# Reordered weight loads, a later wait for x's low part, and scatter before gather in a top-1 mixture of experts

## The chip, the cores and the metric

The kernel runs on one core of one Trainium2 chip. The metric is device time in microseconds of a whole execution. The core's engines are TensorE (PE in the rows; its weight loads PEld), VectorE (DVE), ScalarE (ACT), GpSimd (POOL) and SyncE (SP), which here issues the plain DMAs; GpSimd issues the indirect ones.

## The reference

Attention with a compressive memory gives a row of 512 values for each of 2304 tokens; a router then sends each token to one of eight experts, each two matrix products with a relu between them, and the result is scaled by two gates.

```
x = attention(q, k, v, M_prev, z_prev, beta)      # [2304, 512]
logits = x @ w_gate                               # [2304, 8]
e_idx = argmax(logits, axis=1)
gate_w = softmax(logits)[arange(N), e_idx]
eom = 1 / (1 + exp(-(x @ w_output_gate)))
for e in range(8):
    mask = e_idx == e
    h = maximum(x[mask] @ w1[e], 0)               # [n, 1024]
    out[mask] = gate_w[mask, None] * eom[mask, e, None] * (h @ w2[e])
```

## The kernel before

Attention and routing fill the span up to about 210 us and are not touched by the change. x is stored to DRAM (`x_tokens`), and a table made on the chip (`slot_tok_i`) says which token stands in which lane of which tile. The experts are put in an order found at run time, so that places 0 to 7 alternate between large experts (even places) and small ones (odd places). A tile of a large expert holds 128 tokens and multiplies in three products of split operands (high x high, low x high, high x low: lines 1774 to 1776); its weights are loaded raw in pieces of 512 KB (`w_raw`, `load_layer`) and split by ScalarE (`high`, line 830) and VectorE (`low`, line 1290). A tile of a small expert holds 32 tokens and multiplies its weights as they are (`w_small[0]` for the first layer, `w_small[1]` for the second, each one load of 2 MB: `load_small`, lines 562 and 565). Here there are 27 tiles: 18 large, 9 small. Place 1 has one tile, place 3 two, place 5 one, place 7 five.

TensorE works on two tiles at a time. In `small_tile(t)` it does tile t's first layer, then part of tile t-1's second layer, then transposes the x of tile t+1 (into the PSUM bank STK) and the hidden layer of tile t, then the rest of tile t-1's second layer. From STK, VectorE copies `x_small`, ScalarE makes `x_hi`, and VectorE then makes `x_lo` (the low part); a small tile's first layer reads only `x_small`.

Each engine runs its own program in order and waits on semaphores. Those of this case:
- `xT_small`, `xT_lo`: `x_small` or `x_lo` of a tile is made.
- `y_done`: ScalarE has scaled a tile's result into `x_ring`. TensorE waits for it before it begins the next second layer, GpSimd before it scatters the tile.
- `small_read`, `small_free`: `w_small[0]` or `w_small[1]` may be overwritten.
- `lo_done`: a piece of a large expert's weights is split, so its `w_raw` piece may be overwritten.
- `stored`: a scatter has landed. `gathered`: the gathers that have landed. `x_ready`: how many tiles of x VectorE may read.

`x_ring` holds eight tiles; a tile's x is gathered into it (line 662) and its result written over it and scattered to `out` (line 746). GpSimd's `scatter(t)` does both: the gather for tile t+6 goes into the slot of tile t-2. From tile 18 on each scatter stands in an `If` on the number of tiles (line 758), one inside the other. Gathers for tiles that don't exist are issued too, with no valid rows.

Of the kernel before, what the change touches and what calls it, by code (L numbers as in the profile page):

```python
# [5 lines left out]
def memory_attention_top1_moe(nc, qt, kt, v, m_aug_in, m_t_in, w_pair_in, beta, w1, w2, out):  # L6
# [3 lines left out]
    f32, f32r, bf16, i32 = mybir.dt.float32, mybir.dt.float32r, mybir.dt.bfloat16, mybir.dt.int32  # L10
# [66 lines left out]
    def sb(name, shape, dt=f32, where=None):  # L77
        return (where or ctx).enter_context(nc.sbuf_tensor(name, shape, dt))
# [46 lines left out]
    r_offs = sb("r_offs", [P, 2 * E + 1, E + 1])  # L125
    first_f = sb("first_f", [P, 2 * E + 1])
    first_i = sb("first_i", [P, E + 1], i32)
    last_f = sb("last_f", [P, 2])
    last_i = sb("last_i", [P, 2], i32)
    r_in_early = sb("r_in_early", [P, LAST * TPB, EARLY_TILES, 2], bf16)  # L130
    slot_tok_i = sb("slot_tok_i", [P, ES], i32)

# [329 lines left out]
    with ctx, nc.Block(no_gpsimd_drain=True) as block:  # L462

        @block.sync
        def _(sp):
# [92 lines left out]
            def load_small(e, layer):  # L558
                x = expert_at(e)
                if layer == 0:  # L560
                    sp.wait_ge(small_read, e // 2)
                    sp.dma_start(w_small[0][:, :, :], w1[x, :, :].rearrange("(n r) f -> r n f", r=P)).then_inc(ld_small[0], 16)
                else:
                    sp.wait_ge(small_free, e // 2)
                    sp.dma_start(w_small[1][:, :, :].rearrange("r m (n d) -> r (m n) d", n=2),
                                 w2[x, :, :].rearrange("(n r) d -> r n d", r=P)).then_inc(ld_small[1], 16)
# [11 lines left out]
                         w2[x, :, :].rearrange("(n r) d -> r n d", r=P)).then_inc(ld_small[1], 16)  # L578
            load_layer(4, 0)
            load_small(3, 0)  # L580
            load_layer(4, 1)
            load_small(3, 1)
            load_layer(6, 0)
            load_small(5, 0)
            load_layer(6, 1)
            load_small(5, 1)
            load_small(7, 0)
            load_small(7, 1)

# [1 line left out]
        def _(pool):  # L591
# [143 lines left out]
            total = pool.value_load(first_i[0:1, E:E + 1], min_val=1, max_val=ET)  # L735
            pool.wait_ge(last_known, 1)
            landed = [pool.value_load(last_i[0:1, u:u + 1], min_val=16, max_val=16 * ET) for u in range(2)]

            def scatter(t):

                ahead = t - 2 + XR
                if t > 1 and ahead < ES:
                    pool.wait_ge(stored[t % 2], 16 * (t // 2))
                    gather(ahead, gathered)
                pool.wait_ge(y_done, t + 2)
                nc.gpsimd.indirect_dma_start(  # L746
                    out=out[:, :], out_offset=bass.IndirectOffsetOnAxis(ap=slot_tok_i[:, t:t + 1], axis=0),
                    in_=x_ring[:, t % XR, 0:DM], in_offset=None, bounds_check=N - 1, oob_is_err=False).then_inc(stored[t % 2], 16)
                if t > 1 and ahead < ES:
                    pool.wait_ge(gathered, 16 * (ahead - EARLY_TILES - 1))  # L750
                    pool.sem_inc(x_ready, 1)

            for t in range(N // P):
                scatter(t)
# [5 lines left out]

            for u in range(2):
                pool.wait_ge(stored[u], landed[u])

        @block.scalar
        def _(act):
# [202 lines left out]
        def _(dve):  # L968
# [310 lines left out]
            def last_counts():  # L1279

                total = first_f[:, 2 * E:2 * E + 1]
                link(V.tensor_scalar(last_f[:, 0:1], total, 0.5, -0.25, ALU.mult, ALU.add))
                link(V.tensor_scalar(last_f[:, 1:2], last_f[:, 0:1], ROUND, -ROUND, ALU.add, ALU.add))
                link(V.tensor_tensor(last_f[:, 0:1], total, last_f[:, 1:2], ALU.subtract))
                V.tensor_scalar(last_i[:, :], last_f[:, :], 16.0, None, ALU.mult).then_inc(last_known, 1)

            def low(e, k):
# [229 lines left out]
        def _(pe):  # L1517
# [364 lines left out]
            def expert(e):  # L1882
                def opening(t):


                    wait(pe, xT_lo, t)
                    if t == EARLY_TILES - 1:
                        first_layer(t, 0, range(KD), e)
                        first_layer(t, 1, range(KD), e)
                        second_layer(t, (4, 5), e)  # L1890
                        pe.wait_ge(gather_first[t + 1], 16)
                        turn_halves(t, x_ring[:, t + 1, :])
                        second_layer(t, (6, 7), e)
                        table(FAR_SLOTS, NEAR, ES, 2)
                        return
                    if t == 0:
                        first_products().then_inc(hid_mm, 1)
                    else:
                        first_layer(t, 0, range(KD), e)
                    first_layer(t, 1, (0, 1), e)  # L1900
                    if t == 0:

                        pe.wait_ge(loc_read, G)
                    turn_hidden(t, 0)
                    first_layer(t, 1, (2, 3), e)
                    if t == 0:
                        rank(LAST)
                    else:
                        table(NEAR_SLOTS, EARLY_TILES, NEAR, 1)
                    pe.wait_ge(gather_first[t + 1], 16)  # L1910
                    turn_tile(x_ring[:, t + 1, :])
                    second_layer(t + 1, (0,), e)
                    turn_hidden(t, 1)
                    second_layer(t + 1, range(1, KF if t == 0 else 4), e)

                def tile(t, first):
                    if isinstance(t, int):
                        opening(t)
                        return

                    if not first:
                        pe.wait_ge(xT_lo, t)
                    first_layer(t, 0, range(KD), e, first)
                    first_layer(t, 1, range(KD), e)
                    if first:
                        small_second_layer(t, range(4), e - 1)
                    else:
                        second_layer(t, (0, 1, 2), e)
                    pe.wait_ge(cur_done, t + 1)
                    turn_halves(t, x_cur)  # L1930
                    if first:
                        small_second_layer(t, range(4, KF), e - 1)
                    else:
                        second_layer(t, range(3, KF), e)

                def small_tile(t, first):
                    pe.wait_ge(xT_lo, t)
                    pe.wait_ge(xT_small, t)
                    small_first_layer(t, e, first)
                    if first:  # L1940
                        second_layer(t, (0, 1), e - 1)
                    else:
                        small_second_layer(t, range(3), e)
                    pe.wait_ge(cur_done, t + 1)
                    turn_halves(t, x_cur, 2)
                    if first:
                        second_layer(t, range(2, KF), e - 1)
                    else:
                        small_second_layer(t, range(3, KF), e)

                return small_tile if small(e) else tile
# [60 lines left out]
```

## Time and profile before

| | |
|---|---|
| time, median of 3 runs (lowest to highest) | 459.27 us (458.52 to 459.59) |
| the profiled execution: time | 459.27 us |
| the profiled execution: span, first to last instruction | 457.53 us |
| busy share of PE, DVE, ACT, POOL | 96%, 62%, 57%, 45% |
| mean granted clock of TensorE | 0.993 |

The time counts what lies outside the span, 1.74 us here. A busy share is of the whole span. A row of the timeline gives the start in us, the busy time in us, engine, line and operation, output and inputs, how many were merged, and in brackets how long the engine stood idle before it and what ended that. A granted clock of 1.00 is 2.4 GHz, one of 0.50 is 1.2 GHz; a window's figure is a mean over the window.

### The profile page before, as it was taken

The page shows a single profiled execution, that of the slowest core. Times are in us where ns is not written, and L with a number is a line of the kernel's source. Part 1 is how long each engine was busy: PE and PEld are TensorE (multiplying, and loading weights), DVE is VectorE, ACT ScalarE, POOL GpSimd, SP SyncE. Part 2 cuts the span into 40 slices and gives each one's busy share as a digit, 9 for nine tenths or more (in the row PEclk, how much of TensorE's full clock was granted, in tenths as well). Part 3 has the DMA queues.
Part 4 walks back from the last instruction along what each step waited for, and adds up shares of the span by engine and source line. Part 5 has one row for each costly group of instructions (what it writes and reads, how often), then busy time and mean ns, then how long its engine had stood idle before and what let it go on. Part 6 is the DMA issues. An engine that isn't in the chain of part 4 may idle for free.

```text
span 457.5 us, 13090 instructions
## 1 busy us (share of the span) xinstructions
PE 440.3 (96%) x4885; PEld 337.8 (74%) x4885; DVE 285.8 (62%) x830; ACT 259.1 (57%) x637; POOL 205.8 (45%) x200
## 2 busy tenths in 40 slices
PE   8999999999999999999999999799999999999993
PEld 6677777767777677888888876578887788887662
DVE  5789898999999998886622277262227622222350
ACT  5889998999998876223422275263226522222353
POOL 7666776769899955324311132211112321111334
PEclk9999999999999999999999999899999999999998
DMA  7234443566633822532970129988112740000000
GB/s 234 83 105 118 143 132 107 149 214 232 204 120 106 287 65 75 158 103 65 339 309 24 47 71 391 385 304 317 47 47 63 255 154 16 20 29 28 32 12 19
DMA packets 45143, 64.14 MB, mean 140 GB/s; under 512 B 7454, under 2 KB 26398, under 8 KB 45088
## 3 DMA queue, kind: packets, MB, share of 16 engines
q1 hardware_dynamic: 40288, 53.81, 34.8%
q0 software_dynamic: 4800, 9.60, 6.4%
q8 instruction: 34, 0.56, 0.5%
q14 instruction: 21, 0.17, 0.1%
HBM read 57.86 MB, written 11.94 MB: 153 GB/s over the span
## 4 chain that ended last, share of the span: by engine, by line
PE 91%; DMA 3%; issue 2%; DVE 1%; ACT 1%; POOL 1%; SPq 0%; ACTq 0%; POOLq 0%; DVEq 0%
PE S L1593 29%; PE S L1774 15%; PE S L1775 14%; PE S L1776 14%; PE STK L1593 4%; PE TP_ps L1593 4%; PE TP_ps L1589 4%; DMA w_small<-in_moe_w 3%; PE STK L1809 2%; PE STK L1589 2%; PE TP_ps L1814 2%; PE S L1589 1%; DMA k_pair<-in_kt 1%; ACT x_hi L901 1%; DVE x_lo L1424 0%
## 5 line engine op out<-in xcount | busy, mean ns | idle before, releaser
L746 POOL DMA_INDIRECT out<-x_ring,slot_tok_i x27 | 29.0, 1072 | 168.2 <-ACT x_ring L893 122.8
L801 ACT ACTIVATE probs<-probs,neg_max 128x128 f32<-128x128 f32 (+2 forms) x144 | 82.9, 582 | 6.0 <-DVE neg_max L1043 5.5
L1593 PE MATMUL S<-k_pair,q_pair 64*128 64x256 f32 (+5 forms) x384 | 65.1, 444 | 0.2 <-DMA k_pair<-in_kt 0.2
L901 ACT ACTIVATE x_hi<-STK 128x512 fp32r<-128x512 f32 x25 | 15.0, 598 | 79.7 <-PE STK L1809 62.1
L1043 DVE CUSTOM_DVE_ANT_0 probs<-S,mask 128x128 f32<-128x128 f32 (+3 forms) x128 | 55.1, 486 | 6.7 <-PE S L1593 6.3
L1774 PE MATMUL S<-w_hi0b,hid_hi 128*128 128x512 f32 x144 | 58.9, 409 | 0.0
L1775 PE MATMUL S<-w_lo0b,hid_hi 128*128 128x512 f32 x144 | 56.3, 391 | 0.0
L1776 PE MATMUL S<-w_hi0b,hid_lo 128*128 128x512 f32 x144 | 56.1, 389 | 0.1
L662 POOL DMA_INDIRECT x_ring<-x_tokens,slot_tok_i x33 | 40.2, 1217 | 34.7 <-DMA x_tokens<-r_scale 9.9
L1774 PE MATMUL S<-w_hi,x_hi 128*128 128x512 f32 x137 | 53.9, 393 | 0.0
L1775 PE MATMUL S<-w_lo,x_hi 128*128 128x512 f32 x137 | 53.4, 390 | 0.0
L1776 PE MATMUL S<-w_hi,x_lo 128*128 128x512 f32 x137 | 53.4, 390 | 0.0
L1593 PE MATMUL S<-probs_T,v_nat 128*64 128x64 f32 (+4 forms) x580 | 45.7, 312 | 0.0
L1432 DVE TENSOR_TENSOR hid_lo<-TP_ps,hid_hi 128x512 fp32r<-128x512 f32 x32 | 22.1, 691 | 33.8 <-ACT hid_hi L935 27.1
L639 POOL TENSOR_SCALAR q_exp<-q_exp 128x576 f32<-128x576 f32 x16 | 26.4, 1652 | 33.7 <-PE S L1593 31.8
L1593 PEld LDWEIGHTS S<-probs_T,v_nat 128*64 128x64 f32 x580 | 28.0, 137 | 16.9 <-issue 13.2
L1424 DVE TENSOR_TENSOR x_lo<-STK,x_hi 128x512 fp32r<-128x512 f32 x25 | 17.3, 692 | 36.0 <-ACT x_hi L901 36.0
L1593 PEld LDWEIGHTS S<-k_pair,q_pair 64*128 64x128 f32 (+1 forms) x384 | 29.4, 173 | 13.5 <-ACT out_T L819 7.6
L1415 DVE TENSOR_SCALAR hid<-S 128x512 f32<-128x512 f32 x18 | 12.4, 690 | 41.1 <-PE S L1776 40.9
L1774 PEld LDWEIGHTS S<-w_hi0b,hid_hi 128*128 128x128 f32 x144 | 27.0, 188 | 8.4 <-issue 1.5
L1776 PEld LDWEIGHTS S<-w_hi0b,hid_lo 128*128 128x128 f32 x144 | 27.0, 188 | 5.9
L1775 PEld LDWEIGHTS S<-w_lo0b,hid_hi 128*128 128x128 f32 x144 | 27.1, 188 | 4.7
(254 smaller groups left out, 909.3 us busy)
## 6 DMA issues: line engine op xcount, KB each, us to landing
w_small<-in_moe_w SPq DMA_DIRECT2D x8, 2048.0 KB, 9.0
w_raw<-in_moe_w SPq DMA_DIRECT2D x28, 512.0 KB, 6.6
q_pair<-in_qt SPq DMA_DIRECT2D x15, 288.0 KB, 2.9
k_pair<-in_kt SPq DMA_DIRECT2D x15, 288.0 KB, 3.3
v_nat<-in_v SPq DMA_DIRECT2D x16, 256.0 KB, 3.5
x_tokens<-x_out SPq DMA_DIRECT2D x16, 256.0 KB, 2.4
x_ring<-in_moe_w SPq DMA_DIRECT2D x2, 512.0 KB, 5.0
m_aug<-in_m_aug SPq DMA_DIRECT2D x1, 648.0 KB, 6.5
```

The source lines that it names most:

```text
L639: nc.gpsimd.tensor_scalar(q_exp[:, :], q_exp[:, :], 1.0, None, ALU.min).then_inc(phi_pos, 1)
L662: nc.gpsimd.indirect_dma_start(out=x_ring[:, t % XR, :], out_offset=None, in_=x_tokens[0:rows, :], in_offset=bass.IndirectOffsetOnAxis(ap= ...
L746: nc.gpsimd.indirect_dma_start(out=out[:, :], out_offset=bass.IndirectOffsetOnAxis(ap=slot_tok_i[:, t:t + 1], axis=0), in_=x_ring[:, t % X ...
L801: last = nc.scalar.activation(pr, pr, ACT.Exp, bias=neg_max[:, slot, h:h + 1], scale=-1.0, accum_out=sums[g % 2][:, at, 0:1])
L901: nc.scalar.activation(halves(x_hi[:, :, :]), X_HALVES, ACT.Copy).then_inc(xT_hi, 1)
L1043: last = V.tensor_tensor_reduce(row(slot, h * width, (h + 1) * width), rows, hide, -SCALE, 3.0e38, ALU.add, ALU.min, neg_max[:, slot, h:h ...
L1432: V.tensor_tensor(halves(hid_lo[:, 4 * f:4 * f + 4, :]), HIDDEN_HALVES[f], halves(hid_hi[:, 4 * f:4 * f + 4, :].bitcast(f32)), ALU.subtrac ...
L1589: last = T.transpose(dst[:, q, at:at + TL], row(slot, end - P, end)[half, :], ident[half, half])
L1593: mm = lambda dst, lhs, rhs, start, stop: T.matmul(dst, lhs, rhs, start=start, stop=stop, skip_group_check=True)
L1774: T.matmul(dst, hi, weights(e, k)[:, cols], start=first, stop=False)
L1775: T.matmul(dst, hi, weights(e, k, True)[:, cols], start=False, stop=False)
L1776: return T.matmul(dst, lo, weights(e, k)[:, cols], start=False, stop=last)
```

## The change

Four things change.

On SP, the second layer of small place 3 is loaded ahead of the second layer of large place 4, and that of place 5 ahead of that of place 6. Each load keeps its own waits.

```diff
             load_layer(4, 0)
             load_small(3, 0)
+            load_small(3, 1)
             load_layer(4, 1)
-            load_small(3, 1)
             load_layer(6, 0)
             load_small(5, 0)
+            load_small(5, 1)
             load_layer(6, 1)
-            load_small(5, 1)
```

SP around the load that moves first (w_small 128x8x512 is a small expert's second layer, w_raw 128x2x512 a piece of a large one's second layer, w_raw 128x1024 a piece of its first). Before:

```order
L562 DMA w_small<-in_moe_w 128x4x1024
L509 TENSOR_LOAD expert_i
L509 ISA x2
L515 ISA [waits lo_done1]
L515 DMA w_raw<-in_moe_w 128x2x512
...
L565 ISA [waits small_free]
L565 DMA w_small<-in_moe_w 128x8x512
...
L515 ISA [waits lo_done0]
L515 DMA w_raw<-in_moe_w 128x1024
```

The changed kernel, the same stretch of SP:

```order
L562 DMA w_small<-in_moe_w 128x4x1024
L509 TENSOR_LOAD expert_i
L509 ISA x2
L565 ISA [waits small_free]
L565 DMA w_small<-in_moe_w 128x8x512
...
L515 ISA [waits lo_done1]
L515 DMA w_raw<-in_moe_w 128x2x512
...
L515 ISA [waits lo_done0]
L515 DMA w_raw<-in_moe_w 128x1024
```

The load of 128x8x512, with its wait for `small_free`, has moved from behind the four pieces of 128x2x512 to in front of them.

On PE, the wait for `x_lo` in small tiles moves.

```diff
                 def small_tile(t, first):
-                    pe.wait_ge(xT_lo, t)
                     pe.wait_ge(xT_small, t)
                     small_first_layer(t, e, first)
...
                         small_second_layer(t, range(3), e)
+                    pe.wait_ge(xT_lo, t)
                     pe.wait_ge(cur_done, t + 1)
                     turn_halves(t, x_cur, 2)
```

PE's loop over the small tiles behind an expert's first (S and STK are PSUM, x_cur the next tile's x). Before:

```order
L1593 MATMUL S<-w_small,x_small 32x256 [waits relu_act,relu_dve,xT_small,xT_lo]
L1593 MATMUL S<-w_small,x_small 32x256 x15
L1593 MATMUL S<-w_small,hid_small 32x128 [waits hidT_lo0,y_done,ld_small1]
L1593 MATMUL S<-w_small,hid_small 32x128 x11
L1944 REGISTER_ALU
L1809 MATMUL STK<-ident,x_cur 128x64 [waits hidT_lo1,relu_dve,cur_done,relu_act]
```

The changed kernel:

```order
L1598 MATMUL S<-w_small,x_small 32x256 [waits relu_dve,relu_act,xT_small]
L1598 MATMUL S<-w_small,x_small 32x256 x15
L1598 MATMUL S<-w_small,hid_small 32x128 [waits hidT_lo0,y_done,ld_small1]
L1598 MATMUL S<-w_small,hid_small 32x128 x11
L1949 REGISTER_ALU [waits xT_lo]
L1814 MATMUL STK<-ident,x_cur 128x64 [waits hidT_lo1,relu_dve,cur_done,relu_act]
```

The wait has gone from the first layer's first product to the register step ahead of the transposes.

On GpSimd, `scatter(t)` scatters before it gathers, and `x_ready` is counted up one scatter later; at the end GpSimd also waits for the last gather. For that VectorE computes one more number, 16 times min(tiles, 77) + 1, and GpSimd loads it.

```diff
+            all_gathered = pool.value_load(last_i[0:1, 2:3], min_val=16, max_val=16 * ET)
...
                 ahead = t - 2 + XR
-                if t > 1 and ahead < ES:
+                if t > 1:
                     pool.wait_ge(stored[t % 2], 16 * (t // 2))
-                    gather(ahead, gathered)
                 pool.wait_ge(y_done, t + 2)
                 nc.gpsimd.indirect_dma_start(
...
                 if t > 1 and ahead < ES:
-                    pool.wait_ge(gathered, 16 * (ahead - EARLY_TILES - 1))
-                    pool.sem_inc(x_ready, 1)
+                    if t > 2:
+                        pool.wait_ge(gathered, 16 * (ahead - EARLY_TILES - 2))
+                        pool.sem_inc(x_ready, 1)
+                    gather(ahead, gathered)
...
                 pool.wait_ge(stored[u], landed[u])
+            pool.wait_ge(gathered, all_gathered)
...
+                link(V.tensor_scalar(last_f[:, 2:3], total, float(ES - XR + 2), float(XR - EARLY_TILES - 4), ALU.min, ALU.add))
```

GpSimd's program from the first scatter on. Before:

```order
L746 DMA out<-x_ring,slot_tok_i 2304x512 [waits y_done] x2
L662 DMA x_ring<-x_tokens,slot_tok_i 128x528 [waits stored0]
L746 DMA out<-x_ring,slot_tok_i 2304x512 [waits y_done]
L662 DMA x_ring<-x_tokens,slot_tok_i 128x528 [waits gathered,stored1]
L746 DMA out<-x_ring,slot_tok_i 2304x512 [waits y_done]
```

The changed kernel:

```order
L746 DMA out<-x_ring,slot_tok_i 2304x512 [waits y_done] x2
L746 DMA out<-x_ring,slot_tok_i 2304x512 [waits y_done,stored0]
L662 DMA x_ring<-x_tokens,slot_tok_i 128x528
L746 DMA out<-x_ring,slot_tok_i 2304x512 [waits y_done,stored1]
L662 DMA x_ring<-x_tokens,slot_tok_i 128x528 [waits gathered]
```

Three scatters now stand ahead of the first gather instead of two, and each step ends with a gather instead of a scatter.

## Rows read from the trace of the kernel before

**Rows 1.** The page: busy time and share of PE; granted clock in 40 slices.

```profile
PE 440.3 (96%) x4885; PEld 337.8 (74%) x4885; DVE 285.8 (62%) x830; ACT 259.1 (57%) x637; POOL 205.8 (45%) x200
...
PEclk9999999999999999999999999899999999999998
```

**Rows 2.** Waits of PE from 270 us on: total us, times, longest us.

```profile
PE S L1593 <- DMA w_small<-in_moe_w: 2.9, 2, 2.2
...
PE S L1593 <- DVE x_lo L1424: 1.2, 3, 0.4
```

**Rows 3.** Timeline of PE, 275 to 320 us: tiles 9 to 11.

```profile
281.28 1.93 PE L1593 MATMUL S<-w_small,x_small 128*32 128x256 f32 x32 [0.71 <-DMA w_small<-in_moe_w]
...
289.92 1.93 PE L1593 MATMUL S<-w_small,x_small 128*32 128x256 f32 x32
294.07 1.23 PE L1593 MATMUL S<-w_small,hid_small 128*32 128x128 f32 x24 [2.22 <-DMA w_small<-in_moe_w]
...
298.13 0.50 PE L1828 MATMUL S<-w_hi,x_hi 128*128 128x512 f32 x1
```

**Rows 4.** Timeline of PE, 418 to 458 us: tiles 23 to 25.

```profile
429.17 1.93 PE L1593 MATMUL S<-w_small,x_small 128*32 128x256 f32 x32
430.92 0.84 PE L1593 MATMUL S<-w_small,hid_small 128*32 128x128 f32 x24
...
432.36 1.30 PE L1593 MATMUL S<-w_small,hid_small 128*32 128x128 f32 x40
434.04 1.93 PE L1593 MATMUL S<-w_small,x_small 128*32 128x256 f32 x32 [0.39 <-DVE x_lo L1424]
...
438.91 1.93 PE L1593 MATMUL S<-w_small,x_small 128*32 128x256 f32 x32 [0.39 <-DVE x_lo L1424]
```

**Rows 5.** Windows: us, busy per engine, granted clock, DMA share, GB/s.

```profile
281.30:289.90 8.60, 8.46 (x68) 5.88 (x68) 2.97 (x8) 3.12 (x8) 2.05 (x2) 1.00 1.04 379
...
295.20:298.20 3.00, 3.00 (x57) 2.50 (x53) 0.98 (x2) 0.83 (x2) 0.00 (x0) 0.56 0.76 299
```

**Rows 6.** Timeline of SP, 200 to 460 us: issues of loads.

```profile
275.59 4.47 SPq L515 DMA_DIRECT2D w_raw<-in_moe_w  x4
282.14 0.38 SPq L565 DMA_DIRECT2D w_small<-in_moe_w  x1
283.29 3.15 SPq L515 DMA_DIRECT2D w_raw<-in_moe_w  x4
...
362.29 0.38 SPq L565 DMA_DIRECT2D w_small<-in_moe_w  x1
```

**Rows 7.** Issue to landing: line 515 at 283; line 565 at 362; line 562, all.

```profile
DMA to landing us min/median/max: 12.0/12.9/13.7
...
DMA to landing us min/median/max: 9.1/9.1/9.1
...
DMA to landing us min/median/max: 8.0/8.1/8.9
```

**Rows 8.** Timelines of ACT: conversions in tile 11, a small tile's result.

```profile
300.02 2.01 ACT L830 ACTIVATE w_hi0b<-w_raw 128x1024 fp32r<-128x1024 f32 x2
...
433.96 1.48 ACT L881 ACTIVATE x_ring<-S,x_ring 32x128 f32 x4
```

**Rows 9.** Timeline of POOL, 418 to 458 us: the last scatter.

```profile
453.51 1.01 POOL L746 DMA_INDIRECT out<-x_ring,slot_tok_i  x1 [0.30 <-issue]
```

**Rows 10.** The chain that ended last: handing over the scatter before it.

```profile
450.12 0.53 issue
```

**Rows 11.** Instructions by line, 449 to 458 us: 758, 762, landings of 746 and 662.

```profile
L758 POOLq COMPARE_BRANCH  x2: 34/44/53, 450.7 to 454.4; - x2
...
L762 POOLq EVENT_SEMAPHORE  x1: 17/17/17, 457.1 to 457.1; - x1
...
DMA to landing us min/median/max: 2.3/2.3/2.3
...
DMA to landing us min/median/max: 2.2/2.2/2.2
```

More of the change, by code:

```diff
@@ L127, in memory_attention_top1_moe @@
     first_i = sb("first_i", [P, E + 1], i32)
-    last_f = sb("last_f", [P, 2])
-    last_i = sb("last_i", [P, 2], i32)
+    last_f = sb("last_f", [P, 3])
+    last_i = sb("last_i", [P, 3], i32)
     r_in_early = sb("r_in_early", [P, LAST * TPB, EARLY_TILES, 2], bf16)
```

## The prediction, made before the changed kernel ran

> **What bounds the kernel now.** The page comes first: TensorE (PE) is busy for 96% of the span [rows 1], so a change that adds no work and takes none away can pay only where PE waits, where its clock is low, or in the stretch after its last matmul. The waits of PE from 270 us on, the half in which the change acts, come next [rows 2]: two waits for a load of `w_small`, the longest 2.22 us, and three for `x_lo`, 0.39 us each. I number the 27 tiles from 0; the small ones are 7, 9, 10, 15 and 22 to 26.
>
> The long wait stands in tile 10, the second tile of expert place 3. Its first-layer products start at 289.92, and its 24 second-layer products, the first to read `w_small[1]`, at 294.07 [rows 3]. The load they wait for, S3 below, was issued by SP at 282.14 [rows 6]. Tile 23 shows the same row of work without that wait: first layer at 429.17, second at 430.92, last 40 products from 432.36 for 1.30 us [rows 4]. There the second layer starts 1.75 us after the first, the two overlapping a little, and all is done at 433.66, 2.74 us after it began. In tile 10 the next work, large tile 11, starts at 298.13, 4.06 us after 294.07. The windows say why: from 295.20 to 298.20 the granted clock was 0.56, against 1.00 in the window right behind the shorter wait, 0.71 us up to 281.28 [rows 3, 5]. So the wait costs twice, once as idle time and once as a clock that falls to its lower level of 1.2 GHz after it (0.56 is mostly that level, with a little of 2.4 GHz at the window's end).
>
> **SP's loads.** Before, SP issues place 3's first layer, then place 4's second layer in four pieces (L4), then S3, then place 6's first layer (L6). Now S3 stands ahead of L4. SP had L4's four pieces out by 280.06 (275.59 + 4.47) and then stood at S3's own wait, `small_free`, until just before 282.14 [rows 6], so S3 is issued at 282.14 as before; what goes is the 2 MB of L4 in front of it. That the loads are served in their order is read from L6: issued from 283.29 on, only 1.15 us behind S3, it took 12.0 us and more and landed from 295.3 on, after S3 [rows 6, 7]. The Trainium skill says so too, up to a point (DMA: Bandwidth & Descriptors, section Queues, rings and completion order): on one DMA engine descriptors are taken in ring order, but completion is not first in, first out, since the engines finish on their own. By the first half S3 gains all of L4's time and the sum below holds; by the second a later load can still steal into it, as far as rival (b). L6's rows agree with the first half.
>
> How long S3 takes in an empty queue is shown by its twin, place 7's second layer, issued at 362.29 with nothing ahead: 9.1 us [rows 6, 7]. S3 then lands at 291.2, and the second layer of tile 10 can start when the first layer lets it, at 289.92 + 1.75 = 291.67. Gain 294.07 - 291.67 = 2.40 us. It cannot be more; it is less if loads behind S3 slow it. The first-layer loads show how much: 8.0 and 8.1 us, and 8.9 for one with pieces close behind [rows 7]. With that 0.8 us more S3 lands at 292.0 and the gain is 2.05. I take 2.40, as the twin differs in nothing else.
>
> With no wait left the clock has no reason to fall: the wait of 0.71 us left it at 1.00. Then 294.07 to 298.13 shrinks from 4.06 to tile 23's 2.74: **1.32 us** more. The floor of this term is 0, if the fall at 294 had another cause.
>
> Behind S3 on SP now stand L4, L6 and the rest. L4 is needed by ScalarE's conversions, which began at 300.02 [rows 8] and move to 296.3. L6 landed 1.3 to 5.7 us after S3's 294.0; in its place L4 lands from 292.5 to 296.9, and the conversions take its pieces one by one, about 1.0 us each. The cover of the first piece is 3.8 us, of the last some 2; if it were gone, ScalarE would stand still, with tile 11's relu behind it. The second swap (places 5 and 6) has one answer: the loads are issued well ahead of the places that read them and PE has no wait for them in rows 2: nothing. Places 0 and 1 see no swap.
>
> **x_lo.** In a small tile the first layer reads `x_small` alone. The wait for `x_lo` goes to just before the transposes, which overwrite the bank that `x_lo` is taken from. Queued behind it are those transposes and what they feed, but PE comes to them 2.6 us after the first layer's start, and `x_lo` was done 0.39 us after PE would have started: it is not felt there. Tiles 24, 25 and 26 each gain up to 0.39 [rows 2, 4], 1.17 in all. But what is late next is near: their second layer waits for `y_done`, the result of the tile two before. ScalarE's four scalings began at 433.96 and took 1.48 us [rows 8], ending at 435.44 whatever `x_lo` does. PE, starting tile 24 at 433.66, wants its second layer 1.75 us later, at 435.41, and gets it at about 435.5 instead of 435.79: 0.27. From there the loop is result to result: from PE's last product 0.30 us to the scaling, 1.48 scaling, 0.1 to PE, 0.92 for the 24 products, 0.52 of transposes and 1.30 for the last 40, 4.64 us in place of 4.87 (434.04 to 438.91). So two more times about 0.2: I take **0.64 us**, bounds 0.2 (the first tile alone) and 1.17. PE's wait before the very last second layer hangs on the hidden layer's copy and stays.
>
> **GpSimd.** Gather, scatter, gather, scatter remains the alternation, so a scatter is not earlier: one gather still lies between two scatters. What moves is which one: the gather for tile t+6 now follows scatter t and is counted into `x_ready` after scatter t+1. It is wanted three tiles later, some 14 us in the shortest tiles, and a gather of that stretch lands in 2.2 us [rows 4, 11]: nothing. The new register load stands before the first scatter, for which PE never waits; the one DVE instruction added works on a single column, ahead of a wait of DVE for ScalarE: nothing.
>
> The end does change. Before, the last scatter (453.51) is followed by a branch at 454.4, and GpSimd's next instruction runs at 457.1 [rows 9, 11]; the scatter had landed at 453.51 + 2.3 = 455.8, so the end hangs on the branch, not on it. Now a gather stands between the last scatter and that branch. Handing an indirect DMA over holds the sequencer for 0.53 us [rows 10], and the instructions beside it take a few hundredths: the branch and the end come **0.56 us** later. The gather itself starts by about 455.0 and lands 2.2 us later, at 457.2, ahead of the branch's 457.7. Were the branch to cost nothing, the end would hang on that landing in place of the scatter's: the gather follows the scatter by 1.31 us (1.01 of the scatter and the 0.30 between two such DMAs in rows 9) and lands some 0.15 us sooner after its start, so up to **1.15 us** late. Floor 0.
>
> The Trainium skill gives a reason for the 2.7 us between the two (Runtime: NRT & Kernel Launch, section Instruction fetch mechanics): a taken branch to code outside the fetched pages waits for a fetch. Rows 11 agree. By that rule the end moves with the branch; by landings alone it moves by 1.15.
>
> **Sum.** -2.40 - 1.32 - 0.64 + 0.56 = -3.80 us on a span of 457.53, which gives 453.73. The profiled execution took 459.27, 1.74 more than its span, and 459.27 is the median too: **455.5 us**.
>
> **Rivals.**
> (a) The wait goes, the clock falls all the same. For it: the trace has one such fall only, so that the wait made it is inferred. Against: in the row of granted clocks no slice but this, with PE's longest wait, and the last is under 9 tenths [rows 1]. 459.27 - 2.40 - 0.64 + 0.56 = 456.8.
> (b) The swap doesn't do what it says: S3 shares the engines with L4 behind it and lands at 294 as before. For it: the 8.9 among the first-layer loads. Against: L6's landings. 459.27 - 0.64 + 0.56 = 459.2, no change.
> (c) Slower: the three loads of 2 MB in the queue are served evenly. The place is tile 10's wait, the price: 6.3 MB at the 379 GB/s of the first window [rows 5] take 16.6 us, S3 ends near 297 instead of 294, and the clock falls too: 459.2 + 2.9 = 462.1. It decides from a landing of S3 past 294.03. Against it: L6's pieces landed one after the other behind S3, not along with it.
> (d) The end hangs on the last gather's landing: +1.15 in place of +0.56: 456.1, inside the forecast's range.
>
> **Chances.** Forecast with (d) 0.74, (a) 0.10, (b) 0.08, (c) 0.04, and 0.04 for what I don't see, half of it slower. The forecast's own bounds: -2.40 - 1.32 - 1.17 gives 454.4, and -2.05 - 1.32 - 0.2 + 1.15 gives 456.85. (a) reaches 457.7 with the late end (0.59 more) and 0.3 less on `x_lo`. Range 454.4 to 457.7 holds the forecast and (a), some 0.84. A measurement of this kernel can tell about 0.2%, 0.9 us, from no change: faster 0.85, same 0.09, slower 0.06.
>
> **What would show it.** S3 landing at 291 to 292 and tile 10's second layer starting within 2.1 us of its first; a granted clock of 1.00 through 300; tile 11 some 3.7 us earlier; starts of tiles 24 to 26 about 4.65 us apart, with the `x_lo` wait gone and a short one for ScalarE's result in its place; a gather after the last scatter and GpSimd's last branch half a microsecond later beside it. It is wrong if S3 lands past 294, if ScalarE stands before tile 11's conversions, or if the clock dips again.

## The result, and the profile after

The changed kernel took 454.27 us (median of 7 runs, 453.56 to 455.68) against 458.94 before (7 runs, 456.90 to 459.59): ratio 0.991, 95% interval 0.9886 to 0.9933. In a later comparison (e11 below): 454.77 (8 runs) against 457.39 (14 runs), ratio 0.9934, interval 0.9907 to 0.9962. Both intervals lie below 1, so it is faster, by 0.7 to 0.9%. The forecast of 455.5 is 1.2 us above the first median and 0.7 above the second, and both lie in its range. The profiled execution took 453.62 us with a span of 451.87; before, 459.27 and 457.53.

The page of the changed kernel (busy time of PE; granted clock in 40 slices) answers to [rows 1]. The one 8 in the middle of the row of granted clocks, the slice of tile 10, is now a 9:

```profile
PE 437.3 (97%) x4885; PEld 336.5 (74%) x4885; DVE 285.8 (63%) x831; ACT 258.7 (57%) x637; POOL 206.4 (46%) x200
...
PEclk9999999999999999999999999999999999999998
```

Its waits of PE from 270 us on (total us, times, longest us) answer to [rows 2]. No wait for a `w_small` load and none for `x_lo` is left:

```profile
PE STK L1814 <- issue: 0.9, 2, 0.6
PE S L1598 <- issue: 0.6, 3, 0.2
PE S L1598 <- DVEq L1514: 0.5, 1, 0.5
PE S L1598 <- DVE x_small L1433: 0.5, 1, 0.5
PE S L1779 <- ACT x_ring L884: 0.2, 1, 0.2
...
```

Timeline of PE for tiles 9 to 11 (start, us, line, operation, and in brackets idle time and its releaser), as [rows 3]:

```profile
279.73 1.93 PE L1598 MATMUL S<-w_small,x_small 128*32 128x256 f32 x32 [0.50 <-DVE x_small L1433]
...
288.35 1.93 PE L1598 MATMUL S<-w_small,x_small 128*32 128x256 f32 x32
290.10 0.84 PE L1598 MATMUL S<-w_small,hid_small 128*32 128x128 f32 x24
...
293.02 0.47 PE L1833 MATMUL S<-w_hi,x_hi 128*128 128x512 f32 x1 [0.17 <-issue]
```

The second layer of tile 10 starts 1.75 us after the first, where it was 4.15, and tile 11 comes 2.92 us after that, where it was 4.06. A window behind it shows the clock that [rows 5] had at 0.56 (us, busy us of PE, PEld, DVE, ACT and POOL, granted clock, DMA share, GB/s):

```profile
292.00:298.00 6.00, 5.83 (x54) 4.73 (x47) 3.37 (x4) 5.62 (x11) 2.04 (x2) 1.00 1.04 403
```

SP's issues, as [rows 6], and S3's time to landing, as [rows 7]: S3 goes out at 280.80, ahead of L4 and L6, and takes 9.1 us. Counted from the transposes of tile 4 it is issued where it was before, 35.2 us on, as the prediction had it.

```profile
280.80 0.39 SPq L565 DMA_DIRECT2D w_small<-in_moe_w  x1
281.96 7.58 SPq L515 DMA_DIRECT2D w_raw<-in_moe_w  x8
```
```profile
DMA to landing us min/median/max: 9.1/9.1/9.1
```

ScalarE did not stand ahead of tile 11's conversions, which was one of the signs of being wrong: they begin at 294.66 with no idle time before them (300.02 in [rows 8]), and L4's last piece had landed at 296.63, before its conversion.

Timeline of PE, tiles 23 to 26, as [rows 4]. The `x_lo` wait is gone from the first layers; a short idle time stands before the second layers instead, and the starts are 4.31, 4.58 and 4.58 us apart, where they were 4.87, 4.87 and 4.84:

```profile
423.78 1.93 PE L1598 MATMUL S<-w_small,x_small 128*32 128x256 f32 x32
...
428.09 1.91 PE L1598 MATMUL S<-w_small,x_small 128*32 128x256 f32 x32
430.15 0.86 PE L1598 MATMUL S<-w_small,hid_small 128*32 128x128 f32 x24 [0.15 <-issue]
...
432.67 1.91 PE L1598 MATMUL S<-w_small,x_small 128*32 128x256 f32 x32
434.80 0.86 PE L1598 MATMUL S<-w_small,hid_small 128*32 128x128 f32 x24 [0.22 <-issue]
...
437.25 1.91 PE L1598 MATMUL S<-w_small,x_small 128*32 128x256 f32 x32
...
442.54 1.96 PE L1598 MATMUL S<-w_small,hid_small 128*32 128x128 f32 x64 [0.54 <-DVEq L1514]
```

The end on GpSimd, as [rows 9] and [rows 11]: the last two indirect DMAs, then the branch and the instruction behind it (lines 760 and 765; duration in ns, then first and last start):

```profile
447.35 1.00 POOL L746 DMA_INDIRECT out<-x_ring,slot_tok_i  x1 [0.30 <-issue]
449.04 1.04 POOL L662 DMA_INDIRECT x_ring<-x_tokens,slot_tok_i  x1 [0.68 <-issue]
```
```profile
L760 POOLq COMPARE_BRANCH  x3: 34/34/53, 440.6 to 448.8; - x3
```
```profile
L765 POOLq EVENT_SEMAPHORE  x1: 43/43/43, 451.4 to 451.4; - x1
```

### The profile page after: what moved, and what is told of

Read it like the earlier page. It is cut to its first block, busy times and chain, and to the rows that moved or that the text cites. A ratio compares the mean times of both kernels' runs of the same rounds, so it can differ in the third digit from the quotient of the medians.

```text
span 451.9 us, 13113 instructions
## 1 busy us (share of the span) xinstructions
PE 437.3 (97%) x4885; PEld 336.5 (74%) x4885; DVE 285.8 (63%) x831; ACT 258.7 (57%) x637; POOL 206.4 (46%) x200
## 4 chain that ended last, share of the span: by engine, by line
PE 95%; issue 2%; DVE 1%; ACT 1%; POOL 1%; ACTq 0%; POOLq 0%; DVEq 0%
PE S L1598 30%; PE S L1779 15%; PE S L1780 14%; PE S L1781 14%; PE STK L1598 5%; PE TP_ps L1598 4%; PE TP_ps L1594 4%; PE STK L1814 2%; PE TP_ps L1819 2%; PE STK L1594 2%; PE S L1594 1%; DVE probs L1046 1%; ACT x_ring L884 0%; PE TP_ps L1802 0%; POOL x_ring L662 0%
## 5 line engine op out<-in xcount | busy, mean ns | idle before, releaser
L662 POOL DMA_INDIRECT x_ring<-x_tokens,slot_tok_i x33 | 41.2, 1250 | 32.0 <-DMA x_tokens<-r_scale 9.7
L1420 DVE TENSOR_SCALAR hid<-S 128x512 f32<-128x512 f32 x18 | 12.4, 689 | 41.0 <-PE S L1781 40.9
```

The source lines that it names most:

```text
L662: nc.gpsimd.indirect_dma_start(out=x_ring[:, t % XR, :], out_offset=None, in_=x_tokens[0:rows, :], in_offset=bass.IndirectOffsetOnAxis(ap= ...
```

## One table for all kernels: start, middle, end

Each profiled span is cut at two places: the transposes of tile 4 (PE, 246.94 in before), ahead of the moved loads and of every wait of PE that changes (only GpSimd's new order has begun by then), and the start of the last second layer (448.75 in before). All in us; "tile 10" is from its first layer's start to its second's; S3 is issue to landing.

| kernel | start | middle | end | S3 | tile 10 |
|---|---|---|---|---|---|
| before | 246.94 | 201.81 | 8.78 | 11.9 | 4.15 |
| changed | 245.61 | 196.93 | 9.33 | 9.1 | 1.75 |
| the same again (e11) | 246.73 | 197.99 | 9.46 | 10.5 | 2.97 |
| e1 swap only | 246.36 | 197.79 | 8.77 | 8.6 | 1.75 |
| e2 x_lo only | 245.90 | 201.17 | 8.76 | 12.4 | 4.47 |
| e3 GpSimd only | 246.45 | 200.21 | 9.50 | 11.9 | 4.38 |
| e4 swap and x_lo | 246.74 | 198.34 | 8.77 | 10.7 | 2.99 |
| e5 PE busy in the wait | 246.55 | 200.53 | 8.82 | 12.2 | 4.18 |
| e6 S3 behind L6 too | 246.11 | 208.21 | 8.78 | 16.7 | 9.96 |
| e7 gather ahead of the wait | 245.24 | 197.45 | 7.44 | 8.8 | 1.75 |
| the same again (e12) | 248.78 | 196.97 | 7.52 | 8.6 | 1.75 |

Of the 5.66 us between the two profiled spans, 1.33 lies ahead of the first cut, 4.88 in the middle, and the end gives 0.55 back. The start is not counted as the change's: the identical changed kernel has 245.61 and 246.73, and e7 and e12, identical too, 245.24 and 248.78.

## The experiments

**e1: the two swaps alone**, on the kernel before.

```diff
             load_small(3, 0)
+            load_small(3, 1)
             load_layer(4, 1)
-            load_small(3, 1)
...
             load_small(5, 0)
+            load_small(5, 1)
             load_layer(6, 1)
-            load_small(5, 1)
```

> The kernel before with nothing but the two swapped loads on SP. Theory: this edit carries the gain, 2.40 us of wait plus 1.1 to 1.3 us of clock, so -3.5 to -3.7 us against the kernel before (ratio about 0.992); the trace shows S3 issued some 14.6 us before tile 10's second layer would want it no more, landing 9.1 us after its issue, no wait of PE for it, a granted clock of 1.00 from 272 us to the last product, and the x_lo waits of 0.39 us in tiles 24 to 26 still there. Rival 1 (the clock falls there whatever PE waits for): -2.4 us and a window near 0.56 again. Rival 2 (S3 shares the engines with the pieces behind it): S3 lands about 11.9 us after its issue and the time is that of before.

454.99 us (12 runs) against 457.69 (31): ratio 0.9923, interval 0.9896 to 0.9949. S3 took 8.6 us, tile 10's second layer waited for nothing, the middle shrank by 4.02, the three `x_lo` waits stayed. Rivals (b) and (c) are out: S3 lands earlier and is not slowed to 16 us by the loads behind it. Most of the gain is here. The medians differ by 2.70 us, less than the 3.5 to 3.7 expected. That was reckoned from an execution of before whose clock had fallen, and only a part of the runs are like it: 12 of the 31 of before have a mean granted clock of 0.994 or less, and 1 of the 12 here.

**e2: the x_lo wait alone.**

```diff
                 def small_tile(t, first):
-                    pe.wait_ge(xT_lo, t)
                     pe.wait_ge(xT_small, t)
...
                         small_second_layer(t, range(3), e)
+                    pe.wait_ge(xT_lo, t)
                     pe.wait_ge(cur_done, t + 1)
```

> The kernel before with nothing but the later wait for x_lo on PE. Theory: -0.6 to -0.8 us, too little for the times, so read in the trace: from the first layer of tile 23 to the very last second layer 18.76 us instead of 19.58, tiles 24 to 26 starting 4.58 us apart, and a wait of about 0.2 us ahead of their second layers. The long wait of tile 10 and the low clock behind it stay. Rival (the wait for x_lo was only one of two that ended together): the distance stays at 19.5 us.

458.16 us (12 runs): ratio 0.9994, interval 0.9967 to 1.0021. The time can't tell 0.6 us from nothing; the trace can. From tile 23's first layer to the last second layer it is 18.78 us, where before had 19.58 and the changed kernel has 18.76: 0.80 gained. Tile 10 stands as before, and the clock falls behind it (the first view ends at 294.00, so that it shows 12 of the 24 products):

```profile
293.72 0.54 PE L1593 MATMUL S<-w_small,hid_small 128*32 128x128 f32 x12 [2.54 <-DMA w_small<-in_moe_w]
```
```profile
295.20:298.40 3.20, 3.20 (x43) 2.57 (x39) 0.80 (x2) 1.72 (x5) 0.00 (x0) 0.50 0.64 250
```

**e3: the GpSimd part alone** (its diff stands with the change).

> The kernel before with nothing but the GpSimd part (scatter before gather, x_ready one scatter later, the last gather waited for). Theory: +0.56 us, at the very end alone: from the end of the last scaling to the end of the span 0.5 to 0.6 us more, with a gather of 2.1 us from issue to landing after the last scatter, landing ahead of GpSimd's next instruction behind the branch. Rival 1 (the end hangs on the gather's landing): +1.15. Rival 2 (an earlier scatter lets something start earlier): the time falls, by a change before the last tile.

458.94 us (12 runs): ratio 1.0018, interval 0.9986 to 1.005, which can't tell it from none. In the trace the end is 9.50 where before had 8.78: 0.72 later, where 0.56 was expected. But this run showed something else. Tile 10 waited as long as in before, and the clock did not fall:

```profile
293.54 0.86 PE L1598 MATMUL S<-w_small,hid_small 128*32 128x128 f32 x24 [2.44 <-DMA w_small<-in_moe_w]
```
```profile
294.50:298.50 4.00, 3.84 (x62) 3.14 (x61) 1.41 (x3) 2.98 (x8) 0.00 (x0) 1.00 0.99 344
```

Its middle is 1.60 below before's with the same order of loads, so a wait of 2.2 to 2.5 us brings the fall in some executions and not in others.

**e4: swap and x_lo together**, the changed kernel without its GpSimd part.

> The changed kernel without its GpSimd part. Theory: -4.3 to -4.5 us against the kernel before, that is 0.56 us faster than the changed kernel, and the trace ends on the branch of GpSimd directly behind the last scatter. Rival (the GpSimd part is worth something that lies elsewhere, as in an earlier x_ready): not faster than the changed kernel, -3.8 us or less.

454.45 us (8 runs): ratio 0.9915, interval 0.9883 to 0.9947. The medians differ by 3.24 us, where 4.3 to 4.5 was expected, for the reason given at e1. The end is 8.77, that of before, so the later end of the changed kernel is the GpSimd part's. S3 took 10.7 us here, in the same order of loads, and tile 10 waited 1.24 us for it.

**e5: the wait kept, PE busy in it.** Nine products into columns of `S3` that nobody reads stand between tile 10's first and second layer.

```diff
                     small_first_layer(t, e, first)
...
+                        if e == 3:
+                            for _ in range(9):
+                                mm(S3[:, 512:640], iota_f[:, :], iota_f[:, :], True, True)
                         small_second_layer(t, range(3), e)
```

> The kernel before with nine products of 128x128 zeros or counts put between tile 10's first and second layer, into a part of PSUM that nobody reads; they add no wait and fill some 2 us in which PE waited for S3. Theory (the idle wait made the clock fall): S3 lands as before, the second layer starts at 294.0 to 294.4 (less what the start of the run shifts), the granted clock stays at 1.00, and from there to tile 11 it takes 2.8 to 2.9 us instead of 4.06: -1.0 to -1.2 us in all. Rival (the clock falls there for another reason): the fall of some 3.4 us stays and the time is that of before or a little above.

457.18 us (10 runs) against 458.69 (17): ratio 0.9963, interval 0.9925 to 1.0001, which by itself doesn't quite tell it from none. In the trace S3 took 12.2 us, the second layer started 4.18 after the first as in before, and the clock stayed up. The same work from there to tile 11's own pause for tile 10's second half took 8.44 us (293.99 to 302.43), against 9.76 in before (294.07 to 303.83): 1.32 less. To tile 11's start (296.78), the end that the forecast's term of 1.32 has, it is 2.79 against 4.06: 1.27.

```profile
291.68 2.27 PE L1593 MATMUL S<-iota_f 128*128 128x128 f32 x18
293.99 0.86 PE L1593 MATMUL S<-w_small,hid_small 128*32 128x128 f32 x24
```
```profile
294.00:298.00 4.00, 3.83 (x81) 3.11 (x82) 0.98 (x2) 2.07 (x6) 0.62 (x1) 1.00 0.85 332
```

This trace alone would not show that the products kept the clock up, since it stayed up in e3 without them. The runs say more: all ten have a mean granted clock of 0.995 or more, while 11 of the 17 of before beside them have 0.994 or less. So in tile 10 it is PE's standing still, not the load or the place, that brings the fall; e3 shows that it doesn't always.

**e6: S3 later still**, behind L6 as well as L4.

```diff
             load_layer(4, 1)
-            load_small(3, 1)
             load_layer(6, 0)
+            load_small(3, 1)
```

> The kernel before with S3 moved one load further back, behind the four pieces of place 6's first layer. Theory (loads are served in their order): S3 lands some 5.4 us later than before, as late as those pieces landed, PE waits 7.5 to 8 us instead of 2.2, and the time rises by 5.4 us, with no more than 0.3 us more lost to the clock, since it is already low when work resumes. Rival (the loads in the queue are served side by side): S3 lands within 1 to 2 us of before, and the time hardly moves.

464.91 us (4 runs): ratio 1.0134, interval 1.0078 to 1.019. S3 landed 5.5 us later than in before (299.52 against 294.03), tile 10 stood for 8.0 us, and its second layer ran at the lower clock. L6's pieces landed up to 293.57, S3 after them. Place in the queue is what sets the landing. The middle grew by 6.40 us where 5.4 was expected: 5.81 in tile 10, and 0.51 ahead of it, where tile 9 waited 1.44 us for place 3's first layer instead of 0.71.

```profile
299.56 1.51 PE L1593 MATMUL S<-w_small,hid_small 128*32 128x128 f32 x24 [8.02 <-DMA w_small<-in_moe_w]
```
```profile
299.50:303.30 3.80, 3.74 (x64) 3.08 (x68) 0.90 (x2) 0.83 (x2) 0.00 (x0) 0.50 0.00 0
```

**e7 and e12: the gather handed over ahead of the wait for the scatter's rows**, all else as in the changed kernel. No gather then follows the last scatter.

```diff
                     pool.wait_ge(stored[t % 2], 16 * (t // 2))
-                pool.wait_ge(y_done, t + 2)
-                nc.gpsimd.indirect_dma_start(
...
                     gather(ahead, gathered)
+                pool.wait_ge(y_done, t + 2)
+                nc.gpsimd.indirect_dma_start(
```

> The changed kernel with GpSimd's steps in another order: x_ready counted up for the gather before last, then the gather, then the wait for y_done and the scatter; the last gather still waited for at the end. Theory (the end hangs on when GpSimd comes to its branch): behind the last scatter nothing is left but the branch, which no longer waits for a landing; it comes some 1.2 us earlier than in the kernel before and 1.8 us earlier than in the changed one, counted from the last scaling, and the end then hangs on the last scatter's landing: -1.7 to -1.9 us against the changed kernel. Rival (the end hangs on the gather's landing): the end is where the kernel before had it, -0.6 us.

452.18 us (6 runs) against 458.69: ratio 0.9863, interval 0.9821 to 0.9905. The end is 7.44, 1.89 below the changed kernel's. The branch now comes 0.46 us ahead of the last scatter's start on the engine instead of 1.47 behind, and its pause lies beside that DMA (the scatter, line 760's branch, the instruction behind it):

```profile
447.44 1.00 POOL L751 DMA_INDIRECT out<-x_ring,slot_tok_i  x1 [0.30 <-issue]
```
```profile
L760 POOLq COMPARE_BRANCH  x3: 34/34/53, 440.0 to 447.0; - x3
```
```profile
L765 POOLq EVENT_SEMAPHORE  x1: 43/43/43, 449.5 to 449.5; - x1
```

The scatter landed at 449.74 (2.3 us after its start), 0.2 us behind that instruction, so in this profile the end hangs on the landing.

Both were then run on one chip, beside each other:

> The changed kernel as it is, beside the kernel with the gather ahead of the scatter's wait, on one chip: 453.5 to 455.7 as before. If its time moves with the moment at which TensorE's clock first rises, its profiled execution lies above or below by that.

> The changed kernel with the next gather handed over ahead of the wait for the scatter's rows, as in the run before: 1.9 us below the changed kernel on the same chip (1.6 to 2.2), since the last scatter is followed by no gather and GpSimd's branch of 2.6 us lies beside its transfer. If the gain seen before came from a lucky start, the two agree within 0.5 us.

454.77 (8 runs) and 454.35 us (7 runs, ratio to before 0.9926, interval 0.9898 to 0.9955). The traces repeat the end, 9.46 and 7.52. The medians differ by 0.42 only, not by the 1.6 to 2.2 expected but within the 0.5 that was named for the rival, a lucky start. So 1.9 us is shown at the end of the span; in the whole time it is not. In the two profiled executions e12 was 2.05 us behind at tile 4 (248.78 against 246.73), while tile 10 of e11 waited 1.22 us; starts and landings of that size can hide it. Over all their runs on record the spans have medians of 451.6 (13 runs) against 452.5 for the changed kernel (15 runs).

**e8: ScalarE's part of the step shortened.** Only two of the four scalings of a small tile's result are made; half the columns of those tiles are left out.

```diff
-                for q in range(4):
+                for q in range(2):
```

> The changed kernel with two of the four scalings of every small tile's result left out, so that half of those tiles' columns of the output are missing; a result takes 0.74 instead of 1.48 us. Theory (with x_lo out of the way, PE waits for ScalarE's result in tiles 24 to 26): the waits of 0.15 to 0.22 us ahead of the second layers go, and tiles 24 to 26 start about 4.36 us apart instead of 4.58; in the trace 0.5 to 0.7 us from tile 23's first layer to the last second layer, besides what the end of the kernel gains from a shorter last result. Rival (PE's own sequencing sets the 4.58): the starts stay 4.58 us apart.

453.48 us (4 runs), ratio 0.988 (0.9825 to 0.9934). The theory fell: starts at 424.79, 429.10, 433.69 and 438.27 are 4.31, 4.59 and 4.58 apart, as in the changed kernel, and from tile 23 to the last second layer it is 18.77 us, against 18.76. The idle time moved from the second layer to the transposes:

```profile
435.42 0.84 PE L1598 MATMUL S<-w_small,hid_small 128*32 128x128 f32 x24
436.64 0.46 PE L1814 MATMUL STK<-ident,x_cur 64*128 64x64 f32 x8 [0.38 <-issue]
```

**e9 and e10: VectorE's part shortened, then both.** In the changed kernel the transposes also wait for VectorE's half of the relu, behind the copy of the next rows and three copies of the scale (DVE, then PE):

```profile
434.05 0.43 DVE L1499 COPY x_cur<-x_ring 128x512 f32 x1 [0.86 <-ACT hid_small L960]
434.51 0.46 DVE L1506 COPY x_ring<-x_ring  x3
434.98 0.43 DVE L1508 TENSOR_SCALAR hid<-S 64x256 f32<-64x256 f32 x1
```
```profile
435.62 0.46 PE L1814 MATMUL STK<-ident,x_cur 64*128 64x64 f32 x8
```

The relu ends at 435.41; ScalarE's scalings end at 434.71, and the 24 products behind them at 435.66. Both let the transposes go at about the same time, 435.62. e9 puts the relu first:

```diff
                     next_rows_apart(t)
-                    for q in range(1, 4):
-                        V.tensor_copy(x_ring[q * QT:(q + 1) * QT, ring(t), DM:DM + 1], x_ring[0:QT, ring(t), DM:DM + 1])
                     dve.wait_ge(hid_mm, 2 * t + 2)
                     V.tensor_scalar(hid[TL:P, 0:256], S3[TL:P, 0:256], 0.0, None, ALU.max).then_inc(relu_dve, 1)
+                    for q in range(1, 4):
+                        V.tensor_copy(x_ring[q * QT:(q + 1) * QT, ring(t), DM:DM + 1], x_ring[0:QT, ring(t), DM:DM + 1])
```

> The changed kernel with one edit: in a small tile VectorE takes its half of the first layer's result through the relu before it copies the three scale columns, not behind them. In the changed kernel a step of the last small tiles is 4.58 us (first layers at 428.09, 432.67, 437.25). Two theories of what sets that. One chain alone, VectorE's: copy of the next rows at 434.05, three scale copies, relu 434.98 to 435.41, transposes on TensorE at 435.62; without the 0.46 of copies in it the step falls to about 4.3, the last second layer starts 0.6 to 0.9 earlier behind tile 23 (18.76 in the changed kernel, then about 18.0) and the time falls by as much. Two chains of equal length: ScalarE's four scalings end at 434.70, the 24 products of the second layer stand behind them (434.80 to 435.64), and the transposes behind those, so the transposes start at the same place whichever chain is shortened alone: step 4.55 to 4.58, no change in time within 0.2. I hold the second, since shortening ScalarE's part alone left the step at 4.58.

> The changed kernel with both edits: the relu ahead of the scale copies on VectorE, and only two of the four scalings of a small tile's result on ScalarE, so that half of the columns of those tiles are missing. If two chains of equal length set the step of 4.58, it falls now, to 4.2 to 4.35, and the last second layer starts 0.7 to 1.1 earlier behind tile 23's first layer than the 18.76 of the changed kernel. If neither chain sets it, it stays at 4.58.

e9: 453.95 us (6 runs) against 454.77 of the changed kernel on that chip, ratio to before 0.9918 (0.9891 to 0.9945), not to be told from it; starts 4.27, 4.49 and 4.55 apart, and 18.59 us from tile 23 to the last second layer where the changed kernel has 18.76. e10 (one run, 453.59 us): 4.30, 4.24 and 4.25 apart, and 17.77 us, 0.99 less. So two chains of nearly equal length set the step, and only shortening both shows:

```profile
429.52 1.91 PE L1598 MATMUL S<-w_small,x_small 128*32 128x256 f32 x32
...
433.76 1.91 PE L1598 MATMUL S<-w_small,x_small 128*32 128x256 f32 x32
...
438.01 1.91 PE L1598 MATMUL S<-w_small,x_small 128*32 128x256 f32 x32
```

## Why the prediction was right, point by point

**The sum.** The four terms measured -2.40, -1.14, -0.82 and +0.55, together -3.81 where the forecast had -3.80. That the sum agrees so well is partly luck: the clock's term came out 0.18 smaller and the one for `x_lo` 0.18 larger. Another 0.52 was gained in places that no term had, so that middle and end together gave 4.33.

**The wait of tile 10: forecast 2.40, measured 2.40** (4.15 to 1.75) in the profiled execution. S3's 9.1 us was the twin's time to the tenth. That was luck. In the nine profiles with S3 ahead of L4 (those of the table, and e8 with 10.0, e9 with 9.0, e10 with 9.7) it took 8.6 to 10.7 us, and tile 10 waited up to 1.24 us again. "The twin differs in nothing else" was the weak sentence: behind the twin there is no queue, behind S3 eight pieces go out within 9 us. The twin itself took 8.9 to 9.5 us in all 14 profiles. My bound of 0.8 us for that was too small, since the runs showed up to 1.6 on top of 9.1. That the pieces behind S3 cause the longer times is likely and not shown: no run has S3 in front with nothing behind it. Of the Trainium skill's two halves (DMA: Bandwidth & Descriptors, section Queues, rings and completion order) the first, that each DMA engine takes descriptors in ring order, agrees with e6, where S3 landed behind all that was issued ahead of it. The second, that completion is not first in, first out, leaves room for the spread, but no run here shows that it makes it. The order pays more than the spread costs: S3 took 11.9 to 12.4 us behind L4 and 10.7 at most ahead of it. Rival (c)'s price was also reckoned from a wrong start: 16.6 us behind S3's issue at 282.14 is 298.7, not 297.

**The clock: forecast 1.32, measured 1.14** from tile 10's second layer to tile 11 (4.06 to 2.92). The missing 0.18 is the idle time of 0.17 ahead of tile 11's first product: the forecast's 2.74 ends with the last of the 40 products and puts it at nothing. e5, with the clock up at the same place, has 1.27 between the same ends. What the prediction didn't see is that this term belongs to an execution, not to the kernel. Each run lists its span and mean granted clock. Of 62 runs of before, 28 have a mean of 0.996 or more and a median span of 455.05; 24 have 0.991 to 0.995 and 456.9; 10 have 0.990 or less and 459.5. The profiled one, at 0.993 and 457.5, is of the second kind. Of 15 runs of the changed kernel 12 are at 0.996 or more, with 452.4. The groups are rough, since the mean also holds the low clock behind the last product: e5's profiled execution has 0.995 without any other fall. So against the runs of before at a high clock the change gains some 2.7 us, about 2.40 + 0.82 - 0.55, and the rest of its gain is that fewer of its runs lose clock. On the chip of e1 and e4, 1 of the 20 runs with the swap has 0.994 or less, and 12 of the 31 of before. Rival (a) was the wrong question, "falls or not", about something that happens in a part of the runs.

**x_lo: forecast 0.64, measured 0.82** (0.80 in e2). By second layers, counted from tile 23's first layer, the three tiles gained 0.25, 0.22 and 0.26, where I had 0.27 and twice about 0.2, and the very last second layer 0.09, where I had nothing. The step is 4.58, forecast 4.64. My 0.64 was below its own pieces: 0.27 and twice 4.87 - 4.64 make 0.73, and the loop's terms add to 4.62, not 4.64. The reason I gave, the result on ScalarE as the only thing that sets the pace, was incomplete: e8 to e10 show two chains of nearly equal length.

**GpSimd: forecast +0.56, measured +0.55,** by the mechanism named. In before the branch waited for the gather under way, which landed at 454.33; now it waits for one in the same way and also stands behind the hand-over of one more, from 448.26 to 448.82. The agreement to the hundredth is luck, since the same part gave 0.72 in e3 and 0.68 in e11. From branch to next instruction it is 2.59 us, before 2.66, and the gather had landed 0.24 us ahead of that instruction (449.04 + 2.13 = 451.17): (d) is out. In e7 the pause stays 2.6 us and lies beside the DMA. The Trainium skill's reason (Runtime: NRT & Kernel Launch, section Instruction fetch mechanics) is that a taken branch to code outside the fetched pages waits for a fetch of it. The trace agrees: in each of the 14 profiles one packet on the instruction queue (q14 in the DMA view) lies in the pause. In the changed kernel it starts 0.98 us behind the branch and takes 0.49.

**Not in the sum.** Place 3's first layer landed 8.3 us after its issue in place of 8.9, tile 9 waited 0.50 for `x_small` instead of 0.71 for that load, and with 0.03 more up to tile 10 that gave 0.24. Another 0.2 was gained before the transposes in tile 11 (PE's idle time there is 0.56, before 0.75). Middle: 0.24 + 2.40 + 1.14 + 0.28 + 0.82 = 4.88, where 0.28 is what came between tile 11's start and tile 22.

**The base.** I put the sum against 459.27, a median of three runs. By its 62 runs the kernel before lies at 456.1 + 1.7 = 457.8: the difference of medians, 4.67 us in the first comparison and 2.62 in the last, moves with how many runs of either kernel lose clock (in the last, 7 of 14 of before and 2 of 8 of the changed kernel have 0.994 or less); for the first, before's clocks are not on record.

## What to carry over

Of two loads in one queue, put the one that is read first in front, and price the gain by its own size in that queue, with one to two microseconds of doubt for what follows behind it. Where a step has been freed of one wait, follow both engines that feed it: here shortening either alone gave 0.2 us or nothing, and both together 1 us in four tiles. A code path's last branch belongs beside a transfer that must be waited for anyway; and a single profiled execution should be placed among the runs by its granted clock before a stall in it is priced.

## What the runs showed of the chip that I had not expected

**The start of the run moves with the clock, by a microsecond or more.** The record of the granted clock begins at 7.70 us in before and at 4.60 in the changed kernel; the same six products (PE, 128x128) show why that matters, first before, then changed:

```profile
5.47 1.65 PE L1593 MATMUL S<-iota_f 128*128 128x128 f32 x6
```
```profile
4.94 0.94 PE L1598 MATMUL S<-iota_f 128*128 128x128 f32 x6
```

Over the eight runs e1 to e8 it begins between 5.0 and 7.4 us, and the mark at tile 4 goes roughly with it (245.24 to 246.74). The clock can also fall again: in e11 at 11.17 and in e12 at 12.81, just behind the start, and in e10 at 152.42 in the middle of attention, where PE had been idle for 0.97 us at 150.3, as it is in before. In e11 PE had not stood for more than 0.21 us at a time in the 5 us ahead of the fall, so a long wait is not what every fall needs. The windows of e11 and e10:

```profile
11.20:14.50 3.30, 3.30 (x40) 2.66 (x38) 1.43 (x4) 2.79 (x7) 2.46 (x2) 0.50 0.49 132
```
```profile
152.50:155.80 3.30, 3.30 (x19) 2.03 (x19) 2.63 (x8) 1.70 (x7) 2.60 (x4) 0.50 0.98 377
```

Why some executions fall and others with the same waits don't, these runs don't settle.

**The branch at GpSimd's end cost 2.57 to 2.87 us** until the next instruction in all 14 profiles, whatever stood ahead of it, with 53 ns of its own. The packet on the instruction queue starts 0.98 to 1.27 us behind the branch, and the next instruction runs 1.1 to 1.3 us after that packet's end.
